# First stage of a fused attention and feed-forward kernel: one written-out order per engine, apply by chunks, weights awaited by blocks

## The diff under test

- The slot plans are replaced by one list of pieces for each engine's whole first stage, written out; the last number of a piece is its half. "up", "hi", "g", "lo", "d0" and "d12" carry no number: they run through the 128 products in order.
- The normalisation of half 0 is done in three groups of columns (1 group is "0, 1"), that of later halves in one piece ("0, 3"). The load of half 0 is split the same way.
- The apply goes by chunks of tokens (6 operations on 16 strided pieces each) instead of by groups of blocks (3 operations, wider), and power, inverse and key factors of half 0 too; queries of a chunk wait for their chunk only.
- The single counters between engines become one for each kind of work. Queries and keys are stored and loaded apart from each other; chunk 1 has layout buffers of its own.
- In step 0 an "up" waits only for the pieces of weight it reads, and a "down" too.
- The lanes, the sums and the second stage stay as they are.

```diff
-GROUPS = [(0, 6), (6, 12), (12, 16)]
+CL = KT * CB
+
+GROUPS = [(0, 5), (5, 10), (10, BLK)]
+NG = len(GROUPS)
...
-            big=sb("big", [P, 5, SLOT]),
+            big=sb("big", [P, 6, SLOT]),
             wrk=sb("wrk", [P, 2, SLOT]),
-            prd=sb("prd", [P, SLOT]),
...
+def norm_cols(first, end):
+    return slice(GROUPS[first][0] * LANES, GROUPS[end - 1][1] * LANES)
+
+
+def chunk_lanes(t, first, end):
+
+    return t.rearrange("p (a b) -> p a b", b=NB)[:, :, first * CB:end * CB]
...
-SP_PLAN = {
-    0: [("store", 2, 1)],
-    1: [("v", 2, 1)],
-    3: [("kT", 2, 1)],
...
+SP_ORDER = [
+    ("a", 0, 1, 0), ("a", 1, 2, 0), ("a", 2, 3, 0), ("k", 0), ("q", 0, 0), ("v", 1, 0), ("v", 0, 0), ("a", 0, 3,
+    1), ("w", 0, 1, 0), ("w", 1, 2, 0), ("w", 2, 3, 0), ("w", 3, 4, 0), ("w", 4, 5, 0), ("w", 5, 6, 0), ("w", 6,
+    7, 0), ("w", 7, 8, 0), ("w", 8, 9, 0), ("w", 9, 10, 0), ("w", 10, 11, 0), ("w", 11, 12, 0), ("w", 12, 13, 0),
...
-DVE_PLAN = [
-    ["lo", "g", ("block", 4, 2), ("mask", 0, 0, 1), ("mask", 0, 1, 1)],
-    ["lo", "g"],
-    [("block", 5, 2), ("qk", 2, 1), "lo", "g", ("block", 6, 2), ("state", 0, 1), ("block", 7, 2)],
...
+PE_ORDER = [
+    ("kt", 0, 0), ("a", 0, 0, 0), ("a", 0, 1, 0), ("y", 0, 0), ("st", 0, 0), ("kt", 1, 0), ("a", 1, 0, 0), ("a",
+    1, 1, 0), ("y", 1, 0), ("st", 1, 0), ("kt", 2, 0), ("a", 2, 0, 0), ("a", 2, 1, 0), ("y", 2, 0), ("st", 2, 0),
+    "up", "up", "up", "d0", "d12", "up", "d0", "d12", "up", "d0", "d12", "up", "d0", "d12", "up", "d0", "d12",
+    "up", "d0", "d12", "up", "d0", "d12", "up", "d0", "d12", "up", ("kt", 0, 1), "d0", "d12", "up", ("a", 0, 0,
+    1), ("a", 0, 1, 1), "d0", "d12", ("y", 0, 1), ("st", 0, 1), "up", ("kt", 1, 1), "d0", "d12", ("a", 1, 0, 1),
+    ("a", 1, 1, 1), "up", ("y", 1, 1), ("st", 1, 1), "d0", "d12", "up", ("a", 2, 0, 1), ("a", 2, 1, 1), "d0",
+    "d12", "up", "d0", ("y", 2, 1), "d12", "d0", "d12", "d0", "d12", "up", "up", "up", "d0", "d12", "up", "d0",
...
+DVE_ORDER = [
+    ("power_in", 0, 1, 0), ("power_in", 1, 2, 0), ("power_in", 2, 3, 0), ("scale", 0, 0, 1, 0), ("scale", 1, 0, 1,
+    0), ("scale", 0, 1, 2, 0), ("scale", 2, 0, 1, 0), ("scale", 1, 1, 2, 0), ("scale", 0, 2, 3, 0), ("scale", 2,
+    1, 2, 0), ("scale", 1, 2, 3, 0), ("normalise", 0, 1, 0), ("scale", 2, 2, 3, 0), ("block", 1, 0), ("w_lo", 0,
+    1, 0), ("block", 2, 0), ("w_lo", 1, 2, 0), ("block", 3, 0), ("w_lo", 2, 3, 0), ("block", 4, 0), ("normalise",
+    1, 2, 0), ("w_lo", 3, 4, 0), ("block", 5, 0), ("w_lo", 4, 5, 0), ("block", 6, 0), ("w_lo", 5, 6, 0), ("block",
...
+    0), ("level", 0, 0), ("w_lo", 13, 14, 0), ("level", 1, 0), ("w_lo", 14, 15, 0), ("level", 2, 0), ("level", 3,
+    0), ("w_lo", 15, 16, 0), ("level", 4, 0), ("apply", 0, 0), ("q", 0, 0), ("power", 0, 1, 0), ("apply", 1, 0),
+    ("invert", 0, 0, 1, 0), ("invert", 1, 0, 1, 0), ("power", 1, 2, 0), ("kk", 0, 1, 0), ("q", 1, 0), ("invert",
+    0, 1, 2, 0), ("k", 0, 0), ("invert", 1, 1, 2, 0), ("kk", 1, 2, 0), ("apply", 2, 0), ("k", 1, 0), ("q", 2, 0),
+    ("power", 2, 3, 0), ("power_in", 0, 3, 1), ("invert", 0, 2, 3, 0), ("invert", 1, 2, 3, 0), ("kk", 2, 3, 0),
+    ("mask", 0, 0, 0), ("mask", 0, 1, 0), ("k", 2, 0), ("state", 0, 0), ("scale", 0, 0, 3, 1), ("mask", 1, 0, 0),
+    ("mask", 1, 1, 0), ("scale", 1, 0, 3, 1), ("xlo", 0, 0), ("scale", 2, 0, 3, 1), ("state", 1, 0), ("normalise",
+    0, 3, 1), ("mask", 2, 0, 0), ("mask", 2, 1, 0), ("carry", 1), ("xlo", 1, 0), ("block", 1, 1), ("state", 2, 0),
+    ("block", 2, 1), ("block", 3, 1), ("block", 4, 1), ("block", 5, 1), ("block", 6, 1), ("block", 7, 1), ("xlo",
+    2, 0), ("block", 8, 1), ("block", 9, 1), ("block", 10, 1), ("power_in", 0, 3, 2), ("block", 11, 1), "g",
...
+    "lo", ("state", 1, 6), ("k", 1, 7), ("q", 2, 7), "g", ("xlo", 1, 6), "lo", ("k", 2, 7), "g", "lo", "g", "lo",
+    ("mask", 2, 0, 6), "g", "lo", ("mask", 2, 1, 6), "g", "lo", "g", "lo", ("state", 2, 6), "g", ("xlo", 2, 6),
+    "lo", "g", "lo", "g", "lo", "g", ("mask", 0, 0, 7), "lo", ("mask", 0, 1, 7), "g", "lo", "g", "lo", ("state",
+    0, 7), "g", "lo", ("xlo", 0, 7), ("mask", 1, 0, 7), "g", ("mask", 1, 1, 7), "lo", "g", "lo", "g", "lo",
+    ("state", 1, 7), "g", ("xlo", 1, 7), "lo", "g", "lo", ("mask", 2, 0, 7), "g", ("mask", 2, 1, 7), "lo", "g",
+    "lo", "g", "flag", "lo", ("xlo", 2, 7), "g", "lo", "g", "lo", "g", "lo", "g", "lo", ("up_cut", 0), "g",
+    ("up_cut", 1), "lo", ("up_cut", 2), "g", "lo", "g", ("up_cut", 3), "lo", ("up_cut", 4), "g", ("up_cut", 5),
+    "lo", ("up_cut", 6), "g", ("up_cut", 7), "lo", ("up_cut", 8), "g", ("up_cut", 9), "lo", "g", ("up_cut", 10),
+    "lo", ("up_cut", 11), "g", "lo", "g", "lo", "g", "lo", "g", "lo", "g", "lo", "g", ("next", "dve_norm"), "lo",
...
+ACT_ORDER = [
+    ("squares", 0, 1, 0), ("squares", 1, 2, 0), ("root", 0, 1, 0), ("squares", 2, 3, 0), ("root", 1, 2, 0),
+    ("root", 2, 3, 0), ("set", 0), ("inverse", 0, 1, 0), ("inverse", 1, 2, 0), ("inverse", 2, 3, 0), ("nim", 0, 1,
+    0), ("w_hi", 0, 1, 0), ("w_hi", 1, 2, 0), ("w_hi", 2, 3, 0), ("w_hi", 3, 4, 0), ("nim", 1, 2, 0), ("w_hi", 4,
+    5, 0), ("w_hi", 5, 6, 0), ("w_hi", 6, 7, 0), ("w_hi", 7, 8, 0), ("w_hi", 8, 9, 0), ("nim", 2, 3, 0), ("w_hi",
...
+        def keys(n):
+            return spare[0] if n == 1 else kT[:, :, :]
+
+        def queries(n):
+            return spare[1] if n == 1 else qT[:, :, :]
...
+        def sp_a(sp, h, first, end):
+            cols = norm_cols(first, end)
+            sp.dma_start(big[:, rows_of(h), cols], aP[h][:, :, cols])              .then_inc(a_first[first] if h == 0 else a_loaded[1], 16)
...
         def sp_kT(sp, n):
             sp.wait_ge(k_stored, 16 * (n + 1))
-            wait(sp, a_done, 2 * n)
-            sp.dma_start(kT[:, :, :], kd[n % 4]).then_inc(kT_loaded, 16)
+            wait(sp, a_done, 2 * (n if n > 2 else n - 1))
+            sp.dma_start(keys(n), kd[n % 4]).then_inc(kT_loaded[n % 2], 16)
 
         def sp_qT(sp, n):
             sp.wait_ge(q_stored, 16 * (n + 1))
-            wait(sp, y_done, n)
-            sp.dma_start(qT[:, :, :], qd[n % 4]).then_inc(qT_loaded, 16)
+            wait(sp, y_done, n if n > 2 else n - 1)
+            sp.dma_start(queries(n), qd[n % 4]).then_inc(qT_loaded[n % 2], 16)
...
-        def act_nim(act, h):
-            act.wait_ge(norm_dve, 5 * h + 5)
-            wait(act, pow_dve, pow_count(h))
-            nc.scalar.activation(big[:, NIM, :], big[:, IM[h % 2], :], ACT.Copy, scale=-1.0)\
-              .then_inc(norm_act, 1)
...
+        def act_nim(act, h, first, end):
+            act.wait_ge(normalised, NG * h + end)
+            wait(act, kk_done, NCH * h)
+            cols = norm_cols(first, end)
+            nc.scalar.activation(big[:, NIM, cols], big[:, IM[h % 2], cols], ACT.Copy, scale=-1.0)\
+              .then_inc(nim_done, end - first)
...
+            for g, (first, _) in enumerate(GROUPS):
+                if max(first, 1) == j:
+                    dve.wait_ge(nim_done, NG * h + g + 1)
...
-        def dve_apply(dve, h, g):
-            first, end = GROUPS[g]
-            m = (end - first) * LANES
-            cols = slice(first * LANES, end * LANES)
-            at = scan_from(h) + K_APPLY + 3 * g
-
-            rest = big[:, NIM, 0:2 * m] if g < len(GROUPS) - 1 else prd[:, 2 * m:4 * m]
-            view = [t.rearrange("p (c a) -> p c a", c=2) for t in (prd[:, 0:2 * m], rest)]
-
-            def lanes(t):
-                return t.rearrange("p c (j a) -> p c j a", a=LANES)
-
+        def dve_apply(dve, h, c):
+
+            at = scan_from(h) + K_APPLY + PER_APPLY * c
+            re, im = [chunk_lanes(big[:, row[h % 2], :], c, c + 1).rearrange("p (j k) b -> p j k b", k=KT)
+                      for row in (RE, IM)]
+            run = [pre[:, r, :].rearrange("p (k b) -> p k b", b=NB)[:, :, c * CB:(c + 1) * CB] for r in range(3)]
+            parts = [prd[:, i * CL * BLK:(i + 1) * CL * BLK].rearrange("p (j k b) -> p j k b", k=KT, b=CB)
+                     for i in range(NCH)]
             dve.wait_ge(scan_link, at)
-            for f, rows in enumerate((RE[h % 2], IM[h % 2])):
-                nc.vector.tensor_tensor(lanes(view[f]), lanes(wide(big[:, rows, cols], 1, 2)),
-                                        wide(pre[:, 1 - f:3 - f, :], 2, end - first), ALU.mult).then_inc(scan_link, 1)
-            dve.wait_ge(scan_link, at + 2)
-            nc.vector.tensor_tensor(pair(big, h % 2)[:, :, cols], view[0], view[1], ALU.add)\
-              .then_inc(scan_link, 1)
-
...
-        def pe_up(pe, s, i):
-            t = s * NF1 + i
-            if t == 0:
-                pe.wait_ge(w_cut, n_w)
+        def pe_up(pe, t):
+            s, i = t // NF1, t % NF1
+            if s == 0:
+                pe.wait_ge(w_cut, i // 2 + 1)
             if i == 0:
...
                 pe.wait_ge(g_lo_done, t + 1)
+                if s == 0:
+                    pe.wait_ge(w_cut, n_w // 2 + i // 2 + 1)
...
```

(178 more changed lines are left out.)

382 lines of the change are left out of this document (182 added, 200 removed), and 96 rows, old and new, of tables (ACT_ORDER, DVE_ORDER, PE_ORDER, SP_ORDER).

## What the kernel has to compute

```python
mag = np.sqrt(a_re * a_re + a_im * a_im)
scale = np.minimum(mag, 0.999) / (mag + 1e-06)
a_re_n, a_im_n = (a_re * scale, a_im * scale)
for t in range(S):                      # B, H, S, D = 4, 8, 768, 48
    ar, ai = (a_re_n[:, :, t, :, None], a_im_n[:, :, t, :, None])
    new_re = ar * S_re - ai * S_im
    new_im = ar * S_im + ai * S_re
    kv = np.einsum('bhd,bhe->bhde', k[:, :, t], v[:, :, t])
    S_re, S_im = (new_re + kv, new_im)
    y[:, :, t] = np.einsum('bhd,bhde->bhe', q[:, :, t], S_re)
# first feed-forward part, w_in 384x2048, w_out 2048x384
h = x @ w_in
g = np.where(h >= 1, h, np.where(h <= -1, 0.0, (h + 1) ** 2 / 4))
x = g @ w_out
# second part, width 1536
xn = x / np.sqrt(np.mean(x * x, axis=-1, keepdims=True) + 1e-06) * rms_g
gate = xn @ w_gate
out = (gate / (1.0 + np.exp(-gate)) * (xn @ w_val)) @ w_out2
```

## The kernel as it stood

| what | value |
|---|---|
| time, median of 3 runs | 1131.96 us (1130.32 to 1133.15) |
| the profiled execution's own time, and its span | 1132.15 us, 1130.6 us |
| TensorE busy | 1006.1 us (89%) |
| VectorE busy | 686.1 us (61%) |
| ScalarE busy | 512.9 us (45%) |
| first "up" matmul of the first stage starts | 134.2 us |
| last "down" matmul of the first stage starts | 675.4 us |
| granted clock of TensorE, 110 to 130 us and 200 to 600 us | 0.50 and 1.00 |

### Its profile

How to read it: one execution, slowest core, us unless ns; L and a number is a source line. 1 busy time by engine, 2 the same in 40 slices (tenths; PEclk the granted TensorE clock), 3 DMA queues, 4 the chain that set the end, 5 groups by cost and what they waited for, 6 DMA issues and landing times.

```text
span 1130.6 us, 14940 instructions
## 1 busy us (share of the span) xinstructions
PE 1006.1 (89%) x5832; PEld 905.2 (80%) x5832; DVE 686.1 (61%) x1208; ACT 512.9 (45%) x815; POOL 34.9 (3%) x34
## 2 busy tenths in 40 slices
PE   0034599999999999999999989999999999999997
PEld 0024589999999999999999988888888888888886
DVE  4988979989899898998633653422423224223221
ACT  5423456575665767655545853323233223232211
POOL 0000000000000000000000007000000000000000
PEclk9998599999999999999999999999999999999999
DMA  5256451734617245271631523010010000000000
GB/s 181 84 153 196 124 183 36 207 122 115 196 42 244 77 140 175 71 217 29 179 87 57 161 55 120 1 56 1 1 56 0 27 28 0 28 0 1 28 1 31
DMA packets 76759, 99.23 MB, mean 88 GB/s; under 512 B 4754, under 2 KB 60050, under 8 KB 75666
## 3 DMA queue, kind: packets, MB, share of 16 engines
q1 hardware_dynamic: 69554, 81.81, 24.3%
q10 hardware_dynamic: 7136, 16.52, 4.3%
HBM read 65.28 MB, written 33.03 MB: 87 GB/s over the span
## 4 chain that ended last, share of the span: by engine, by line
PE 62%; DVE 16%; DMA 9%; ACT 7%; issue 4%; ACTq 1%; SPq 0%; POOL 0%; DVEq 0%
PE s_val L1316 13%; PE s_gate L1316 13%; PE s_acc L1297 13%; PE f_acc L308 8%; PE f_up L299 8%; DMA f_big<-aP 4%; PE f_turn L804 2%; DMA kd<-f_kpk 2%; DVE f_ramp L722 1%; DMA f_qT<-qd 1%; DVE f_prd L563 1%; DVE f_prd L620 1%; ACT f_wrk L442 1%; DVE f_g_lo L727 1%; PE f_turn L822 1%
## 5 line engine op out<-in xcount | busy, mean ns | idle before, releaser
L1268 DVE TENSOR_TENSOR s_silu<-s_silu,s_val 128x512 f32<-128x512 f32 x72 | 49.4, 686 | 233.8 <-PE s_val L1316 233.8
L308 PE MATMUL f_acc<-f_g_hi,f_wo_hi 128*128 128x384 f32 x384 | 134.2, 349 | 5.2 <-DVE f_g_lo L727 5.2
L299 PE MATMUL f_up<-f_x_hi,f_wi_hi 128*128 128x384 f32 x384 | 131.6, 343 | 7.0 <-DVE f_x_lo L717 7.0
L299 PE MATMUL f_up<-f_x_hi,f_wi_lo 128*128 128x384 f32 x384 | 129.4, 337 | 0.0
L308 PE MATMUL f_acc<-f_g_hi,f_wo_lo 128*128 128x384 f32 x384 | 129.3, 337 | 0.0
L308 PE MATMUL f_acc<-f_g_lo,f_wo_hi 128*128 128x384 f32 x384 | 129.2, 337 | 0.0
L299 PE MATMUL f_up<-f_x_lo,f_wi_hi 128*128 128x384 f32 x384 | 129.2, 336 | 0.0
L1246 ACT ACTIVATE s_g_hi<-s_silu 128x512 fp32r<-128x512 f32 x72 | 45.5, 632 | 158.9 <-DVE s_silu L1268 158.9
L511 ACT ACTIVATE f_g_hi<-f_ramp 128x384 fp32r<-128x384 f32 x128 | 67.0, 523 | 94.9 <-DVE f_ramp L722 81.0
L1244 ACT ACTIVATE s_silu<-s_gate 128x512 f32<-128x512 f32 x72 | 43.0, 597 | 131.5 <-PE s_gate L1316 131.4
L504 ACT ACTIVATE f_ramp<-f_up,f_consts 128x384 f32<-128x384 f32 x128 | 73.3, 572 | 50.5 <-PE f_up L299 45.5
(11 more groups left out here) (123 smaller groups left out, 2113.9 us busy)
## 6 DMA issues: line engine op xcount, KB each, us to landing
qd<-f_qpk SPq DMA_DIRECT2D x24, 384.0 KB, 3.3
kd<-f_kpk SPq DMA_DIRECT2D x24, 384.0 KB, 3.9
f_kT<-kd SPq DMA_DIRECT2D x24, 384.0 KB, 3.6
f_qT<-qd SPq DMA_DIRECT2D x24, 384.0 KB, 4.3
f_big<-aP ACTq DMA_DIRECT2D x6, 1152.0 KB, 8.8
f_kk<-kP SPq DMA_DIRECT2D x8, 576.0 KB, 5.5
f_qraw<-qP SPq DMA_DIRECT2D x24, 192.0 KB, 3.8
f_v<-vP SPq DMA_DIRECT2D x24, 192.0 KB, 5.0
```

What stands on the lines that cost most here:

```text
L299: last = nc.tensor.matmul(dst, w[:, i, k, :], xs[:, k, :], start=(k == 0 and w is wi[0] and xs is x[0]), stop=(k == KT - 1 and w is wi[1]))
L308: last = nc.tensor.matmul(acc[k][:, :], w[:, i, k * P:(k + 1) * P], g[:, t % LAG, :], start=(i == 0 and w is wo[0] and g is g_hi), stop=(i ...
L1268: nc.vector.tensor_tensor(silu[:, i % LAG, :], silu[:, i % LAG, :], ps_val[i % 2][:, :], ALU.mult)\
```

## Timing with the edit

New time over old: 1.0249, so slower.

The changed kernel takes 1156.53 us (median of 4 runs, 1154.27 to 1166.49) against 1131.14 us for the kernel before: a ratio of 1.0249 (95% interval 1.0220 to 1.0278), so it is 25 us slower, where 1121 us was forecast. The execution that was profiled was the slowest of the four, 1166.49 us with a span of 1164.9 us; its 34 us over the span of before contain some 10 us that the other three did not lose.

What follows compares the result with a forecast made beforehand. VectorE's work up to the last key product was taken as the bound: 483 us plus 30 idle plus a 153 us tail ends the first stage at 666 us, 10 us earlier; forecast 1121 us, range 1104 to 1137 us.

Steps and rivals of the forecast that it cites:

- The bound: First stage, 134 to 560 us: VectorE, 378.5 us busy, taken as setting the length, though TensorE was 413.1 of 426 us busy.
- VectorE's work up to the last key product: First stage: 486 us, plus 10 for the apply, minus about 13 for fewer ramp pairs placed ahead, giving 483 us.
- The idle time: VectorE's waits up to the last key product in the first stage: to be cut from 74 to about 30 us.
- the tail: First stage behind the last key product: 12 more TensorE steps at 3.1 us, growing from 116 to 153 us.
- the waits for ScalarE's squares and for the high parts of the ramps: VectorE's waits for ScalarE in the first stage: said to make up most of its 74 us idle, and to be removed.
- The early start: Start of the first stage: first "up" product near 100 us instead of 134 us, partly lost as TensorE stalls before the second step.
- The extra cost of the apply: VectorE, each half: 18 operations at 549 ns, 9.9 us instead of 8.5 us; about 10 us over eight halves.
- The way to the other side: Slower case: TensorE stalled at the low clock, VectorE keeping over 45 us of waits, added 10 us, longer tail; 1138 us, slower 0.18.

## Afterwards

### Why the prediction was wrong

**The main cause.** The order of the first stage's lists makes the kernel slow (1156.5 us against 1131.1 us): with every new piece kept and only the lists put back into the order of the old slot plan, it took 1129.8 us, 0.9999 times the kernel before. Under the written-out order TensorE idles 33.6 us instead of 11.2 us from the second step on, and is busy 12.6 us longer at a mean granted clock of 0.97 instead of 1.00; the clock falls to its lower level behind each of the five longest waits in steps 1 to 5 (2.3 to 4.9 us). These two make the 35 us by which that stretch is longer in the profiled execution, the slowest of the four; in the median the whole kernel lost 25 us. How the waits arise is shown at one spot: two loads that took 11.2 and 11.7 us to land stood too close ahead of the squares and the matmuls that need them, and since each engine takes its list in order, all three stood still. That the other waits arise in the same way is likely and was not traced.

**The bound was misread.** The prediction took VectorE's work up to the last key product as what sets the time, since VectorE was 89% busy from the first "up" product to there. Cutting 34 us out of VectorE's work in the kernel before won only 6 us (ratio 0.9962). TensorE set the pace there, busy 451 of 462 us, at 68 to 69 us per step, and VectorE had room.

**The idle time was wished away; this is the step that failed.** The forecast added up 483 us of VectorE work to the last key product, 30 us of idle time and a tail of 153 us behind it. The work was 478.7 us and the tail 152 us. The idle time was 79 us, 5 more than before instead of 44 fewer. The 30 us rested on no row. The start of the list did not save waits either: in the first 113 us VectorE idled 34.7 us, where the kernel before idled 24.3 us over the same time, since it waited 17.6 us for TensorE's attention products of the first half. Nor did the waits for ScalarE's squares and for the high parts of the ramps, which were to go, make up most of the 74 us of before; they were 34.7 us:

```profile
DVE f_wrk L628 <- ACT f_wrk L442: 20.3, 7, 5.8
DVE f_g_lo L727 <- ACT f_g_hi L511: 14.4, 11, 4.0
```

With 34 us less work in the kernel before, VectorE idled 27 us more (101 instead of 74 us up to its last key product): much of its idle time follows the other engines, and a sum of one engine's work plus a guessed idle time cannot tell which way it moves.

**The tail was hit by luck.** The forecast took 12 more products behind the last key product, at 3.1 us each, which no row shows; in the traces there were 9 more, 38 instead of 29, at 4.1 us each (66 us for the 16 of step 6). The two errors cancel.

**The early start was right in mechanism and worth nothing.** The first "up" product came at 113 us (about 100 us was forecast, 134 us before), and TensorE did stall in the first step: it took 92 us instead of 72 us. The second step then started at 205.3 us against 206.3 us, so nothing of it was left.

**The extra cost of the apply was sized rightly and did not matter.** Eighteen operations of 551 ns make 9.9 us per half, as forecast, and in the old order they cost nothing in time. Taking most of the apply out under the new order won 9 us, some 3 more than the same cut under the old one, less than the runs can tell apart.

**The way to the other side was named too small.** It spoke of a stalled TensorE at the low clock and of waits that VectorE keeps, with 1138 us; the time was 1156.5 us. VectorE did keep its waits; but the price was taken from the early start, and the stalls that count came in the steps after it. Behind the joint stall of all three engines from 302 to 306 us the granted clock is 0.57 over the next 7 us, and the mean from the second step on is 0.97 where it was 1.00. A clock lower by 0.03 over 497 us is, as an estimate, about 15 us of full-speed work, near the 12.6 us by which TensorE was busy longer. The Trainium skill, "TensorE: Matmul & The Clock Gate", section "HAM oscillation — how this bites in real kernels", describes a kernel that waits for data in every tile and starts each time cold, and prices that at half of the time spent at half clock. The trace agrees with the price, 12.6 us measured against 15 us; here such waits came about once in a step, not in every tile.

**What stays open.** Which distances of the new order, and which engine's list, cost how much. With one of them loosened (the load of the factors issued two ramps later and squared three later) its own waits fell from 8.6 to 1.1 us on TensorE and from 10.8 to 3.2 us on VectorE, yet the kernel took 1158.8 us: other waits took their place, of which some may have come from the moved pieces themselves. The reverse, taking one ramp out of that distance in the order of before, cost 9 us (1138.8 us). So one distance of the list can cost 9 us by itself, and mending one was not enough; that the rest of the loss is spread over the order is an inference, and it was not traced piece by piece.

### What to carry to other kernels

Where several in-order engines pass work around a ring, as here, the distance between a transfer or a copy and the piece that needs it can matter more than the sum of any engine's work; take from each pair of lists how many microseconds lie between issue and use, and hold them against the landing times of a busy stretch (11.7 us here), not against the median (3.6 us). Before an engine's work is taken as the bound, thin it in the fast kernel: if the time nearly stays (6 us won for 34 us of work here), its work is not the bound, and its idle time is no reserve. A head start is worth only what is left of it one step later: 21 us here, and 1 us at the next step.

### What the runs showed of the hardware

- A 384 KB load of the keys, 3.6 us to landing in the median, took 11.7 us when issued 1.3 us behind a 1152 KB load on another engine's queue, with a 576 KB load and a 384 KB store issued 1.8 and 1.0 us ahead of it on its own queue; the large one took 11.2 us itself, with a DMA share of 0.80 and 235 GB/s over 302 to 306 us. With the large load moved away and the other two still there it took 7.9 us, so about half of the delay was the large load's. The Trainium skill, "DMA: Bandwidth & Descriptors", section "Issuing engines are not separate DMA queues", says that transfers started by different engines run on the same 16 DMA engines and interleave; the trace agrees.
- A wait of 4.9 us on TensorE brought a fall of the granted clock (0.57 over the 7 us behind it), and the matmuls of 384 columns there took 520 ns each where they take 330 to 340 ns otherwise. Waits of 2.4 and 2.3 us in the changed kernel were followed by a fall too, while waits of 3.0 and 2.7 us (from 234.5 and 305.9 us) were not in the kernel with the old order in which four loads were issued one ramp later: its granted clock stayed at 1.00. So the length of a wait alone did not decide it.
- Multiplications on pieces of 8 columns in strides took 551 ns for 384 columns, like the key products (549 to 551 ns) and the contiguous low parts of x (552 ns): the stride cost nothing.
